# Queries and keys laid out by feature on the host and split by GpSimd in SBUF, in place of transposes by TensorE

### What is the reference?

```python
def _attn_ref(q, k, v, s) -> np.ndarray:      # q, k, v: (4, 8, 576, 64), s: (4, 8, 576)
    B, H, S, D = q.shape
    scale = 1.0 / np.sqrt(D)
    scores = scale * np.matmul(q, k.transpose(0, 1, 3, 2))
    causal = np.triu(np.ones((S, S), dtype=bool), k=1)
    s_pos = np.maximum(s, 0.0)
    cum = np.cumsum(s_pos, axis=-1)
    bias = -(cum[:, :, :, None] - cum[:, :, None, :])
    scores = np.where(causal, -1000000000.0, scores + np.minimum(bias, 0.0))
    scores = scores - np.max(scores, axis=-1, keepdims=True)
    attn = np.exp(scores)
    attn = attn / (np.sum(attn, axis=-1, keepdims=True) + 1e-09)
    return np.matmul(attn, v).astype(np.float32)
# then x + relu(norm(x) @ w_ch1) @ w_ch2, and a second such block after a mixing of tokens by U @ V
```

### Which lines change?

The host gives queries and keys as [head, feature, token]. Each head's are loaded twice over, so that partitions 0 to 63 and 64 to 127 hold the same 64 features. GpSimd rounds both to fp32r in one instruction of 128 x 1152, subtracts for the low part of the queries (64 x 576) and for that of the keys (128 x 576), two heads ahead. The nine transposes on TensorE, the four copies on ScalarE and the four subtractions on VectorE go. The factor -1/8, which ScalarE applied to the queries, is applied with the bias; the running sums are kept with the other sign and times 8. The freed PSUM bank joins the transposes of the probabilities, which take three banks in turn, not two. The diff is cut to its core; renamings and the removal of semaphores are left out, as are copies and subtractions for the last 64 tokens on ScalarE.

```diff
-            q2s = [sbuf(f"q2{p}", [P, SP_PAD], F32R, small) for p in range(2)]
...
+            k_los = [sbuf(f"k_lo{p}", [P, S], F32R, small) for p in range(2)]
+            pad = sbuf("pad", [P, 352], F32, small)
             pt_los = [sbuf("pt_lo0", [P, pt_cols], F32R, small), pt_lo1]
-            k_his = [sbuf(f"k_hi{p}", [P, S], F32R, small) for p in range(2)]
-            k_los = [sbuf(f"k_lo{p}", [P, S], F32R, small) for p in range(2)]
+            qk_his = [sbuf(f"qk_hi{p}", [P, 2, SP_PAD], F32R, small) for p in range(2)]
             prob = [sbuf(f"prob{p}", [P, SP_PAD], F32, small) for p in range(2)]
-            q_raw = sbuf("q_raw", [P, QT - 1, D], F32, small)
-            k_raw = sbuf("k_raw", [P, QT - 1, 2, D], F32, small)
-            last_raw = sbuf("last_raw", [P, 2, D], F32, small)
+            qk_raws = [sbuf(f"qk_raw{p}", [P, 2, S], F32, small) for p in range(2)]
...
-        def k_bank(u):
-
-            return up[1] if isinstance(u, int) and u == 0 else up[0]
-
-        def pt_bank(i):
-
-            return up[1] if i % 2 else ps_pt[:]
+        def pt_bank(p, i):
+
+            return (up[0], up[1], ps_pt[:])[(QT * p + i) % 3]
+
+        def tiles_since(p, i):
+
+            n = QT * p + i
+            return 3 if n >= 3 else n + 2 * QT - next(x for x in range(2 * QT - 1, -1, -1) if x % 3 == n % 3)
 
...
-            def load_k(u):
-                wait(sp, kt_done, u)
-                for a in range(2):
-                    sp.dma_start(k_raw[:, :, a], whole_tiles(k_f, u)).then_inc(k_loaded, 16)
-
-            def load_last(u):
-                waits_apart(sp, (lt_done, u))
-                for flat, to in ((q_f, slice(0, LAST)), (k_f, slice(LAST, P))):
-                    sp.dma_start(last_raw[to], last_tile(flat, u).unsqueeze(1).to_broadcast([LAST, 2, D])).then_inc(last_loaded, 16)
+            def load_qk(u, p):
+
+                waits_apart(sp, (qk_lo_done, 2 * (u - 1)))
+                for a, src in enumerate((q, k)):
+                    sp.dma_start(qk_raws[p][:, a], src[bass.ds(u, 1)].to_broadcast([2, D, S])).then_inc(qk_loaded[p], 16)
...
                 if exists(u + 1):
                     load_v(u + 1)
+                if exists(u + 3):
+                    load_qk(u + 3, 1 - p)
                 if exists(u + 2):
                     load_sums(u + 2, p)
-                if exists(u + 3):
-                    load_q(u + 3)
                 if not first:
                     store_head(*before(m, p))
-                if exists(u + 3):
-                    load_k(u + 3)
...
-            load_q(0)
-            load_k(0)
-            load_last(0)
-
-            sp.wait_ge(ncum_done, 1)
-            sp.dma_start(ncum_dram, ncum[:]).then_inc(ncum_stored, 16)
-            load_q(1)
-            load_k(1)
-            sp.wait_ge(ncum_stored, 16)
+            load_qk(0, 0)
+            load_qk(1, 1)
+
+            sp.wait_ge(cum_done, 1)
+            sp.dma_start(cum_dram, cum[:]).then_inc(cum_stored, 16)
+            sp.wait_ge(cum_stored, 16)
             for p in range(2):
...
+            def split_scores(u):
+
+                p = u % 2
+                waits_apart(pool, (qk_loaded[p], 32 * (u // 2) + 32), (scores_done, QT * (u - 1)))
+                pool.tensor_scalar(qk_his[p][:, :, 0:S], qk_raws[p][:], 1.0, 1.0, ALU.mult, ALU.mult).then_inc(qk_hi_done, 1)
+                pool.wait_ge(qk_hi_done, u + 1)
+                pool.tensor_tensor(qk_his[p][D:P, 0, 0:S], qk_raws[p][D:P, 0], qk_his[p][D:P, 0, 0:S].bitcast(F32), ALU.subtract).then_inc(qk_lo_done, 1)
+                pool.wait_ge(qk_lo_done, 2 * u + 1)
+                pool.tensor_tensor(k_los[p][:], qk_raws[p][:, 1], qk_his[p][:, 1, 0:S].bitcast(F32), ALU.subtract).then_inc(qk_lo_done, 1)
...
+            for u in range(2):
+                split_scores(u)
             for u in range(HEADS):
                 if u == HEADS - 1:
                     inverse_root(0)
                 split_values(u)
+                if u + 2 < HEADS:
+                    split_scores(u + 2)
                 if 4 <= u < 4 + JC:
...
-            def transpose_q(m, p):
+            def scores(m, p, i):
+
                 u = 2 * m + p
-
-                waits_apart(pe, (q_loaded, 16 * u + 16), (l_lo_done, u))
-
-                bank = up[0][0:D, :].rearrange("d (n t) -> d t n", t=QT - 1)
-                for t in range(QT - 1):
-                    last = nc.tensor.transpose(bank[:, t], q_raw[:, t], ident)
-                last.then_inc(qt_done, 1)
-
-            def transpose_k(m, p):
-                u = 2 * m + p
-                pe.wait_ge(k_loaded, 32 * u + 32)
-
-                if not (isinstance(u, int) and u == 0):
-                    pe.wait_ge(q_lo_done, u + 1)
-                bank = k_bank(u)
-                for t in range(QT - 1):
-                    last = nc.tensor.transpose(bank[:, t * P:(t + 1) * P], twice(k_raw[:, t]), ident)
-                last.then_inc(kt_done, 1)
-
-            def transpose_last(m, p):
-                u = 2 * m + p
-                pe.wait_ge(last_loaded, 32 * u + 32)
-
-                pe.wait_ge(k_lo_done, u + 1)
-                nc.tensor.transpose(up[0][:, 0:P], twice(last_raw[:]), ident).then_inc(lt_done, 1)
-
-            def scores(m, p, i):
-
-                u = 2 * m + p
-                q2, k_hi, k_lo = (a[p] for a in (q2s, k_his, k_los))
+                q2, k_hi, k_lo = qk_his[p][:, 0], qk_his[p][:, 1], k_los[p]
                 if i == 0:
-                    pe.wait_ge(q_lo_done, u + 1)
-                    pe.wait_ge(k_lo_done, u + 1)
-                    pe.wait_ge(l_lo_done, u + 1)
+                    pe.wait_ge(qk_lo_done, 2 * u + 2)
 
                 wait(pe, biased_done, QT * u + (i - 2 if i < 2 else i - 1 if i < QT - 1 else 0))
...
-                waits_apart(pe, (exp_done, QT * u + i + 1), (pt_lo_done, QT * u + i - (0, 2, 1, 1, 1)[i]))
-                r, bank = rows(i), pt_bank(i)
+                waits_apart(pe, (exp_done, QT * u + i + 1), (pt_lo_done, QT * u + i + 1 - tiles_since(p, i)))
+                r, bank = rows(i), pt_bank(p, i)
...
                 transpose_probs(m, p, 1)
-                if not final:
-                    transpose_last(*after(m, p))
                 scores(m, p, 4)
                 if not first:
                     times_values(*before(m, p), 1)
                 transpose_probs(m, p, 2)
-                if more:
-                    transpose_q(*second(m, p))
                 if not final:
                     scores(*after(m, p), 0)
                 transpose_probs(m, p, 3)
                 if not first:
                     transpose_out(*before(m, p))
                 transpose_probs(m, p, 4)
-                if more:
-                    transpose_k(*second(m, p))
...
-            def k_high(m, p):
-                act.wait_ge(kt_done, 2 * m + p + 1)
-                nc.scalar.activation(k_his[p][:, 0:FULL], k_bank(2 * m + p)[:, 0:FULL], ACT.Copy).then_inc(k_hi_done, 1)
...
-            nc.vector.tensor_tensor_scan(ncum[:], ones[:], s_rows[:], 0.0, ALU.mult, ALU.subtract).then_inc(ncum_done, 1)
-
-            def q_low(m, p):
-                dve.wait_ge(q_hi_done, 2 * m + p + 1)
-                q2 = q2s[p]
-                nc.vector.scalar_tensor_tensor(out=q2[D:P, 0:FULL], in0=up[0][0:D, 0:FULL], scalar=-SCALE,
-                                               in1=q2[0:D, 0:FULL].bitcast(F32), op0=ALU.mult, op1=ALU.subtract).then_inc(q_lo_done, 1)
-
-            def k_low(m, p):
-                dve.wait_ge(k_hi_done, 2 * m + p + 1)
-                nc.vector.tensor_tensor(k_los[p][:, 0:FULL], k_bank(2 * m + p)[:, 0:FULL], k_his[p][:, 0:FULL].bitcast(F32),
-                                        ALU.subtract).then_inc(k_lo_done, 1)
-
-            def last_low(m, p):
-                dve.wait_ge(l_hi_done, 2 * (2 * m + p) + 2)
-                q2 = q2s[p][D:P, FULL:S]
-                nc.vector.scalar_tensor_tensor(out=q2, in0=up[0][D:P, 0:LAST], scalar=-SCALE, in1=q2.bitcast(F32),
-                                               op0=ALU.mult, op1=ALU.subtract)
-                nc.vector.tensor_tensor(k_los[p][:, FULL:S], up[0][:, LAST:P], k_his[p][:, FULL:S].bitcast(F32), ALU.subtract)\
-                    .then_inc(l_lo_done, 1)
...
-                nc.vector.tensor_tensor_reduce(out=like(to[:, 0:w]), in0=scored, in1=like(ncum_b[p][:, 0:w]),
-                                               scale=1.0, scalar=3.0e38, op0=ALU.add, op1=ALU.min,
+                nc.vector.tensor_tensor_reduce(out=like(to[:, 0:w]), in0=scored, in1=like(cum_b[p][:, 0:w]),
+                                               scale=-SCALE, scalar=3.0e38, op0=ALU.add, op1=ALU.min,
                                                accum_out=least).then_inc(biased_done, 1)
...
-        a = np.ascontiguousarray(inputs[name])
+        a = inputs[name]
+        if name in ("q", "k"):
+            a = np.transpose(a, (0, 1, 3, 2)).reshape(HEADS, D, S)
```

(123 more changed lines are left out.)

4 lines of the change are left out of this document (removed).

### What does the profiler show before the change?

One profiled execution on the slowest core, in us unless ns is written; L12 is line 12 of the kernel. 1 busy time (PEld: TensorE's weight loads), 2 busy tenths in 40 slices (PEclk: granted clock), 3 DMA queues, 4 the chain that ended last, 5 costly groups with the idle time before them and its releaser, 6 DMA issues.

```text
span 1115.6 us, 21040 instructions
## 1 busy us (share of the span) xinstructions
PE 1053.2 (94%) x6936; PEld 933.7 (84%) x6936; DVE 810.8 (73%) x1732; ACT 556.7 (50%) x1265; POOL 339.2 (30%) x377
## 2 busy tenths in 40 slices
PE   6788888888898999999999999999999999999998
PEld 5677777777786898889888888888988888989887
DVE  6899999999458768867867867976865866765532
ACT  5788888887434344444444434543423432433321
POOL 1154443212106424333424232333332323332100
PEclk9999999999799999999999999999999999999999
DMA  5745545445251321322231342432142233223141
GB/s 156 231 120 133 124 121 131 124 120 156 64 154 57 114 76 57 106 85 77 76 113 58 101 164 98 153 116 89 57 134 99 71 97 112 84 86 113 58 125 46
DMA packets 156260, 118.71 MB, mean 106 GB/s; under 512 B 86496, under 2 KB 131552, under 8 KB 156192
## 3 DMA queue, kind: packets, MB, share of 16 engines
q1 hardware_dynamic: 156192, 117.80, 35.4%
HBM read 98.82 MB, written 18.95 MB: 106 GB/s over the span
## 4 chain that ended last, share of the span: by engine, by line
PE 89%; ACT 3%; DVE 3%; issue 2%; DMA 1%; SPq 1%; POOL 0%; ACTq 0%; DVEq 0%; POOLq 0%
PE ps_up L752 9%; PE ps_up L754 9%; PE ps_up L753 9%; PE ps_acc L799 6%; PE ps_acc L798 6%; PE ps_acc L800 6%; PE ps_s L799 5%; PE ps_s L798 5%; PE ps_s L800 5%; PE ps_x L682 5%; PE ps_s L652 3%; PE ps_pt L663 3%; ACT prob L929 2%; PE ps_up L663 2%; PE ps_up L628 2%
## 5 line engine op out<-in xcount | busy, mean ns | idle before, releaser
L752 PE MATMUL ps_up<-z,w 128*128 128x256 f32 x896 | 255.5, 285 | 4.7 <-DVE z L1272 3.7
L754 PE MATMUL ps_up<-z,w 128*128 128x256 f32 x896 | 254.4, 284 | 0.0
L753 PE MATMUL ps_up<-z,w 128*128 128x256 f32 x896 | 254.3, 284 | 0.0
L564 POOL TENSOR_TENSOR w_f<-raw 128x256 f32<-128x256 f32 x64 | 69.1, 1080 | 411.2 <-DMA raw<-in_moe_w_ch 404.2
L752 PEld LDWEIGHTS ps_up<-z,w 128*128 128x128 f32 x896 | 171.8, 192 | 10.6 <-DVE z L1272 4.1
L753 PEld LDWEIGHTS ps_up<-z,w 128*128 128x128 f32 x896 | 172.1, 192 | 5.1
L754 PEld LDWEIGHTS ps_up<-z,w 128*128 128x128 f32 x896 | 172.5, 192 | 0.0
L798 PE MATMUL ps_acc<-w_hi,h 128*128 128x512 f32 x320 | 127.1, 397 | 1.9 <-DVE x_res L1298 1.9
L799 PE MATMUL ps_acc<-w_lo,h 128*128 128x512 f32 x320 | 127.1, 397 | 0.0
L800 PE MATMUL ps_acc<-w_hi,h 128*128 128x512 f32 x320 | 126.2, 395 | 0.0
L1094 ACT ACTIVATE h<-cs 128x768 fp32r<-128x768 f32 x64 | 54.1, 846 | 125.7 <-DVE cs L1385 125.7
(11 more groups left out here) (170 smaller groups left out, 2646.7 us busy)
## 6 DMA issues: line engine op xcount, KB each, us to landing
raw<-in_moe_w_ch SPq DMA_DIRECT2D x80, 512.0 KB, 3.6
ncum_b<-ncum_dram SPq DMA_DIRECT2D x32, 288.0 KB, 3.5
x_in<-x_dram SPq DMA_DIRECT2D x18, 512.0 KB, 4.2
k_raw<-in_k SPq DMA_DIRECT2D x64, 128.0 KB, 2.5
u_dram<-x_in SPq DMA_DIRECT2D x9, 512.0 KB, 2.8
q_raw<-in_q SPq DMA_DIRECT2D x32, 128.0 KB, 3.1
v_raw<-in_v SPq DMA_DIRECT2D x32, 128.0 KB, 2.2
w_f<-in_moe_w_ch SPq DMA_DIRECT2D x4, 1024.0 KB, 8.3
```

What stands on the lines that cost most here:

```text
L564: pool.tensor_tensor(to[:, I5, 1], a21, a22, ALU.add).then_inc(s1_done, 1)
L752: nc.tensor.matmul(bank, w_hi, z_hi, start=(start and c == 0), stop=False, skip_group_check=True)
L753: nc.tensor.matmul(bank, w_hi, z_lo, start=False, stop=False, skip_group_check=True)
L754: last = nc.tensor.matmul(bank, w_lo, z_hi, start=False, stop=(stop and c == 1), skip_group_check=True)
```

### How fast was the old version?

| quantity | value |
|---|---|
| median of 3 executions | 1117.84 us (1117.03 to 1118.05) |
| span of the profiled execution | 1115.6 us |
| PE busy over the span | 1053.2 us (94%) |
| DVE busy over the span | 810.8 us (73%) |
| ACT busy over the span | 556.7 us (50%) |
| POOL busy over the span | 339.2 us (30%) |
| busy in 220 to 260 us (attention): PE, DVE, ACT, POOL | 34.61, 36.98, 34.57, 7.90 us |
| busy in 140 to 180 us (attention, with the second weights): PE, DVE, ACT, POOL | 34.92, 37.00, 34.69, 17.61 us |
| granted TensorE clock in both stretches | 1.00 |

### What was expected?

It took GpSimd to bound heads 4 to 19 and a shorter chain of waits, mostly through TensorE, the rest; about 14 free heads times 1.6 us save 22 us, sixteen cost nothing, so about 1096 us, range 1074 to 1110.

### What happened to the run time?

The edit cost 16.4% of the run time.

The changed kernel takes 1300.98 us (median of 4, 1299.24 to 1303.49); the kernel before took 1117.59 us beside it. The ratio is 1.164, with a 95% interval of 1.162 to 1.166: 183 us slower.

The account below looks back on a forecast made before the run.

Parts of the forecast that it names:

- its sum: Attention stage: about 14 free heads save 1.6 us each, 22 us; sixteen heads at +0.2 us, less 3 us lead, cost nothing.
- the start stays: Start of the kernel: no change in time, since the first bias already waits for the running sums.
- what stays would let a head pass in about 6.7 us: Attention heads: with the transposes, copies and subtractions removed, a head takes about 6.7 us, 1.7 us less.
- in heads 4 to 19 GpSimd becomes the bound, 8.6 to 8.7 us: Heads 4 to 19: GpSimd also splits second weights, 8.6 to 8.7 us together; heads as slow as before or slightly slower.
- The rival named for the slower side: Attention: GpSimd needs 9.7 us in sixteen heads, 7.4 elsewhere, TensorE's clock below 1.00; about 1130 us; slower given 0.07.

### Why was the prediction wrong?

The prediction was 1096 us, faster; measured were 1301 us. The step that failed is a term that it put at nothing: its sum added up the work of the engines and left out the new load of queries and keys, without a reason. The main cause of the outcome is the form of the new load: queries and keys are read with a leading dimension of 2 copies, and such a transfer is carried by two of the sixteen DMA engines, which were busy without a break: at least two packets were in flight for 99.9% of the time from 100 to 400 us.

- Shown by undoing it: with each load written as two loads of 64 partitions, same bytes, same work on GpSimd, the kernel took 1125.9 us, so 175 of the 183 us are the load's form. With 62 and 2 partitions (62 has no divisor from 3 to 16) it took 1305.8 us, without any broadcast; with 57 and 7 (57 = 3 x 19) 1215.8 us. The traces show floors of 51, 51 and 77 GB/s with 2, 2 and 3 packets in flight at a time, 25.6 GB/s each.
- Why it costs so much: 590 KB a head at 51 GB/s are 11.6 us, against a head of 8.37 us before; with the two engines' share of everything else it is 12.9 us, and a head took 13.5. The running sums wait behind this load and landed after 13.1 us instead of 3.5. VectorE waited 146.5 us for them from 60 to 440 us. At the start the first bias came at 30.7 us, before at 11.1: 19.6 us of the loss, since the first two heads' loads, 1.18 MB, are issued ahead of the sums (with loads of 64 partitions it came at 12.5 us). The prediction had said that the start stays.
- The step "what stays would let a head pass in about 6.7 us" failed too. It took most of the removed work (1.2 us on TensorE, 1.8 on VectorE and as much on ScalarE) from the head. VectorE's busy time fell by only 1.1 us a head, and 1.4 us with the load written for 64 partitions, ScalarE's by 1.1 us in both. With the load so mended the head took 8.6 us, and 8.5 us where GpSimd had slack. Two things held it, one behind the other. First a loop over two heads, with a stretch of 10.3 us through GpSimd's split of the values, SyncE's issues in order and the landing of the sums. Second the clock: before the change TensorE's granted clock was 1.00, without the nine transposes it was 0.90. Nine idle transposes in their places in that kernel, with two banks again for those of the probabilities, brought back 1.00, and it took 1117.2 us in place of 1125.9. With the loads of 64 partitions and the sums issued first, and no idle work, it took 1121.2 us and heads alternated between 7.70 us and 9.33 us, with the same four matmuls at 0.53 and 0.96 us. Four transposes a head that nobody reads, added to that kernel, took 11 us off.
- The step "in heads 4 to 19 GpSimd becomes the bound, 8.6 to 8.7 us" was right in kind and somewhat high: its chain of seven instructions ran in 8.18 us (7.9 busy and gaps). It did not show in the changed kernel, where GpSimd waited for data. With the loads in 64 partitions and TensorE's gaps filled by reordering, spreading the second weights over more heads gave nothing (1113.9 against 1112.0 us); with the sums issued first as well it gave 7 us (1098.2 against 1105.2 us).
- The rival named for the slower side (a fuller GpSimd and a falling clock, 1130 us) was right that the clock would fall. With the loads in 64 partitions the kernel took 1125.9 us, near that number, but with GpSimd faster than forecast and a loop of waits that the rival did not have, so the nearness is luck. Of the 1301 us it explains next to nothing.
- The idea of the change was sound. With the load in 64 partitions, the sums first, two reorderings on TensorE and the splits spread, the kernel took 1098.2 us, 0.982 (0.981 to 0.984) of the kernel before. That is near the forecast 1096 by another route and by luck: 7.66 us in nearly all heads, not 6.7 in half of them, and after edits that the forecast did not have. TensorE was busy 146.6 of 160 us there, 7.0 us of each head; the ends of matmuls are modelled, so this is no exact bound, but it leaves little room for 6.7. What keeps the head above it was not taken apart further.

### What carries over to other kernels?

Read a new transfer's outermost dimension on both sides before its bytes: with counts whose largest divisor up to 16 was 2 or 3, only 2 or 3 engines carried it, and what stood behind it in the queue waited. When work is taken off TensorE, price the gaps it leaves, since the clock may take back what the busy time gave (0.90 in place of 1.00 here), and fill them with other useful work by order or by narrower waits. Look for the next bound before spending on it: spreading GpSimd's work was worth nothing behind one bound and 7 us once that was gone.

### What did the runs show of the hardware?

- One DMA engine moved 25.5 to 25.7 GB/s in rows of 2304 bytes, one every 89 to 90 ns, and a transfer used 2 engines for an outermost 2, 2 for 62 partitions and 3 for 57. The Trainium skill, page DMA: Bandwidth & Descriptors, section Why a DMA increments its semaphore by 16 and not by 1, says that a transfer uses the largest number of engines up to 16 that divides the slowest dimension other than 1 of both sides. These three traces agree with it.
- With the loads in 64 partitions the granted clock was 0.90 in a stage where TensorE's longest single wait was 1.1 us and it was busy for 136.5 of 160 us; before the change it was 1.00 with 139.5 of 160 us. Executions of one kernel can differ: 1102.4 to 1118.3 us for the one with idle transposes and spread splits, 1095.8 to 1099.0 us for the one whose gaps useful work fills.
- GpSimd multiplies one tensor by constants at 1.0 ns a column (1152 columns in 1.15 us), half of the 2.28 us that it takes for as many columns with a broadcast second operand, in the kernel before.
